# Spare products in TensorE's long waits, and an earlier doubling of the first head's high parts

**Profile.** How to read it: one execution, slowest core, us unless ns; L and a number is a source line. 1 busy time by engine, 2 the same in 40 slices (tenths; PEclk the granted TensorE clock), 3 DMA queues, 4 the chain that set the end, 5 groups by cost and what they waited for, 6 DMA issues and landing times.

```text
span 927.7 us, 17277 instructions
## 1 busy us (share of the span) xinstructions
PE 873.1 (94%) x5783; PEld 761.3 (82%) x5783; DVE 575.5 (62%) x929; ACT 485.3 (52%) x842; POOL 85.8 (9%) x114
## 2 busy tenths in 40 slices
PE   4999999999998179999999999999997999999998
PEld 4878778778775178999989989898885999999997
DVE  3787877877876848667667676676758323323322
ACT  3787777777775237557555565564646111111111
POOL 1000000000000012011020110111104011011000
PEclk9999999999999579999999999999998999999999
DMA  6132232332311469868778687686775022022000
GB/s 126 44 75 63 70 74 59 74 70 59 77 34 35 138 214 338 297 226 294 232 247 291 226 275 265 229 295 213 251 306 169 2 68 68 0 68 68 0 23 23
DMA packets 122220, 131.90 MB, mean 142 GB/s; under 512 B 46032, under 2 KB 91216, under 8 KB 122192
## 3 DMA queue, kind: packets, MB, share of 16 engines
q1 hardware_dynamic: 115504, 108.98, 37.6%
q0 software_dynamic: 6688, 22.55, 7.4%
HBM read 110.80 MB, written 14.42 MB: 135 GB/s over the span
## 4 chain that ended last, share of the span: by engine, by line
PE 91%; DVE 4%; SPq 1%; issue 1%; DMA 1%; ACT 1%; POOL 0%; DVEq 0%; ACTq 0%; POOLq 0%
PE ps L814 20%; PE ps L816 20%; PE ps L815 20%; PE ps L761 7%; PE ps L778 7%; PE ps L730 5%; PE ps L732 4%; PE ps L706 3%; PE ps L695 2%; PE ps L807 2%; PE ps L692 1%; PE ps L714 1%; PE ps L869 1%; DVE ffn_w_lo L1465 1%; PE ps L920 0%
## 5 line engine op out<-in xcount | busy, mean ns | idle before, releaser
L1446 DVE TENSOR_TENSOR w_lo<-raw,w_hi 128x1024 fp32r<-128x1024 f32 x152 | 182.7, 1223 | 72.2 <-ACT w_hi L1073 71.4
L1073 ACT CAST w_hi<-raw 128x1024 fp32r<-128x1024 f32 x152 | 156.1, 1051 | 49.8 <-PE ps L816 49.8
L814 PE MATMUL ps<-xT_hi,ffn_w_hi 128*128 128x256 f32 x432 | 123.5, 286 | 2.2 <-DVE xT_lo L1568 2.2
L815 PE MATMUL ps<-xT_lo,ffn_w_hi 128*128 128x256 f32 x432 | 123.4, 286 | 0.0
L816 PE MATMUL ps<-xT_hi,ffn_w_lo 128*128 128x256 f32 x432 | 123.3, 285 | 0.0
L1296 DVE TENSOR_REDUCE negmax<-ps 128x1 f32<-128x768 f32 x96 | 91.6, 954 | 45.2 <-PE ps L732 40.4
L814 PE MATMUL ps<-xT_hi,w_hi 128*128 128x256 f32 x384 | 110.2, 287 | 2.5 <-DVE xT_lo L1454 1.9
L815 PE MATMUL ps<-xT_lo,w_hi 128*128 128x256 f32 x384 | 109.9, 286 | 0.0
L816 PE MATMUL ps<-xT_hi,w_lo 128*128 128x256 f32 x384 | 109.9, 286 | 0.0
L814 PE MATMUL ps<-w_hi,hT_hi 128*128 128x512 f32 x248 | 98.3, 396 | 0.0
L816 PE MATMUL ps<-w_hi,hT_lo 128*128 128x512 f32 x248 | 96.7, 390 | 0.0
(11 more groups left out here) (193 smaller groups left out, 1576.9 us busy)
## 6 DMA issues: line engine op xcount, KB each, us to landing
raw<-in_moe_w SPq DMA_DIRECT2D x152, 512.0 KB, 4.6
expert_out<-y_sb POOLq DMA_DIRECT2D x12, 512.0 KB, 3.5
f_raw<-in_ffn_w SPq DMA_DIRECT2D x3, 1536.0 KB, 13.8
qk<-in_q SPq DMA_DIRECT2D x16, 192.0 KB, 2.6
qk<-in_k SPq DMA_DIRECT2D x16, 192.0 KB, 2.9
vals<-in_v SPq DMA_DIRECT2D x16, 192.0 KB, 2.6
q_hl<-q_top SPq DMA_DIRECT2D x16, 192.0 KB, 2.5
k_top<-k_lh SPq DMA_DIRECT2D x16, 192.0 KB, 2.5
```

What stands on the lines that cost most here:

```text
L814: pe.matmul(dst, a_hi, b_hi, start=first, stop=False)
L815: pe.matmul(dst, a_hi, b_lo, start=False, stop=False)
L1073: act.copy(w_part(0, c), raw[:, c, :]).then_inc(s_split_a, 1)
L1446: dve.tensor_tensor(w_part(1, c), raw[:, c, :], w_part(0, c).bitcast(F32), ALU.subtract).then_inc(s_split_d, 1)
```

**Starting point.**

| | before |
|---|---|
| device time, median of 3 | 929.74 us (928.96 to 929.92) |
| profiled execution | 929.57 us |
| its span | 927.7 us |
| TensorE matmuls busy (PE) | 873.1 us, 94% |
| VectorE busy | 575.5 us, 62% |
| ScalarE busy | 485.3 us, 52% |
| chain that ended last | PE 91%, DVE 4% |
| mean granted TensorE clock | 0.976 |

**Task.**

```python
# attention: a query sees only the keys whose nearest centroid is its own
q_assign = np.argmax(np.einsum('bhsd,hcd->bhsc', q_n, c_n), axis=-1)
k_assign = np.argmax(np.einsum('bhsd,hcd->bhsc', k_n, c_n), axis=-1)
mask = q_assign[:, :, :, None] == k_assign[:, :, None, :]
scores = np.where(mask, scale * np.matmul(q, k.transpose(0, 1, 3, 2)), -1e9)
attn = softmax(scores); x = np.matmul(attn, v)
# experts: the best two of noisy logits
noisy_logits = x @ w_gate + np.log1p(np.exp(x @ w_noise)) * noise
for e in range(E):
    out[mask] += top2_w[mask, k, None] * (np.maximum(x[mask] @ w1[e], 0.0) @ w2[e])
# dense network
h = np.maximum(np.maximum(x @ w1, x @ w2), x @ w3)
return h @ w_out
```

**Change tried.**

- `keep_clock` issues products whose result nobody reads, into a free bank of PSUM. They stand at nine places: six, two, three, eight and five in the prologue, 13 and 18 in the routing, ten and six before the dense network.
- The constants come in two loads behind the identity instead of one: those that the first head needs, and the tables of the routing. The second is issued behind the values.
- The first head's doubling is issued ahead of the values, the second constants and the gate weights.
- The turned centroids go to another bank; TensorE waits for their copies only before the cluster products, and no longer for the other constants, for which VectorE waits now.

```diff
@@ -53,7 +53,7 @@
     tile_no = np.tile(np.arange(T), (P, 2))
     fold = np.concatenate([np.eye(D), np.eye(P - D)])
     q_scale = np.where(np.arange(P) < D, 1.0 / np.sqrt(D), MASK)[:, None]
-    parts = [ident, not_below, ones, rank_c, rank_e, full, step, fresh, carry, row, rows_at, part_no, tile_no, fold, q_scale]
+    parts = [ident, rank_c, fold, not_below, ones, rank_e, full, step, fresh, carry, row, rows_at, part_no, tile_no, q_scale]
     at = np.cumsum([0] + [a.shape[1] for a in parts])
     return np.concatenate(parts, 1).astype(np.float32), [(int(a), int(b)) for a, b in zip(at, at[1:])]
 
@@ -81,6 +81,7 @@
     GROUPS = N // RT
     SLOTS = 2 * QT
     AUG = D + C
+    EARLY = consts_at[3][0]
     K_MARK = 64
     MARKS = K_MARK + C
     TURNED = D + 2 * E
@@ -112,7 +113,7 @@
 
 
         cst = sb("cst", [P, consts_at[-1][1]])
-        (ident, not_below, ones, rank_c, rank_e, full_rows, step_no, fresh, carry, row_no, rows_at, part_no, tile_no, fold, q_scale
+        (ident, rank_c, fold, not_below, ones, rank_e, full_rows, step_no, fresh, carry, row_no, rows_at, part_no, tile_no, q_scale
          ) = [cst[:, a:b] for a, b in consts_at]
         gate1 = sb("gate1", [P, TT])
         gate2 = sb("gate2", [P, TT])
@@ -237,7 +238,8 @@
 
 
         s_ident = sem("identity_loaded")
-        s_consts = sem("other_constants_loaded")
+        s_consts = sem("early_constants_loaded")
+        s_tables = sem("other_constants_loaded")
         s_cent = sem("centroids_loaded")
         s_gatew = sem("gate_weights_loaded")
         s_zero = sem("zeros_ready")
@@ -477,12 +479,21 @@
                 sp.dma_start(vals[h][:], v_pd[bass.ds(head, 1)].rearrange("a p t d -> p (a t) d")
                              ).then_inc(s_v[h], 16)
 
+            def double_high(h, head):
+
+                sp.wait_ge(s_hi, 2 * head + 1)
+                sp.dma_start(q_hl[h][0:D, :].bitcast(F32), q_top[h][0:D, :].bitcast(F32)).then_inc(s_dup, 16)
+                sp.wait_ge(s_hi, 2 * head + 2)
+                sp.dma_start(k_top[h][0:D, :].bitcast(F32), k_lh[h][D:P, :].bitcast(F32)).then_inc(s_dup, 16)
+
             sp.dma_start(ident, consts[:, 0:P]).then_inc(s_ident, 16)
             load_qk(0, 0)
-            sp.dma_start(cst[:, P:], consts[:, P:]).then_inc(s_consts, 16)
+            sp.dma_start(cst[:, P:EARLY], consts[:, P:EARLY]).then_inc(s_consts, 16)
             load_qk(1, 1)
+            double_high(0, 0)
             load_v(0, 0)
             load_v(1, 1)
+            sp.dma_start(cst[:, EARLY:], consts[:, EARLY:]).then_inc(s_tables, 16)
             for half in range(2):
                 for e, w in ((0, w_gate), (E, w_noise)):
                     sp.dma_start(w_gn[half * D:(half + 1) * D, :, D + e:D + e + E],
@@ -495,13 +506,6 @@
                 b, hp = pair_at(u)
                 dst = x_pd[bass.ds(b, 1), bass.ds(hp, 1)].rearrange("b u p t n -> p (b u t) n")
                 sp.dma_start(dst, x_pair[:]).then_inc(s_xst, 16)
-
-            def double_high(h, head):
-
-                sp.wait_ge(s_hi, 2 * head + 1)
-                sp.dma_start(q_hl[h][0:D, :].bitcast(F32), q_top[h][0:D, :].bitcast(F32)).then_inc(s_dup, 16)
-                sp.wait_ge(s_hi, 2 * head + 2)
-                sp.dma_start(k_top[h][0:D, :].bitcast(F32), k_lh[h][D:P, :].bitcast(F32)).then_inc(s_dup, 16)
 
             def second_values(u):
 
@@ -525,7 +529,6 @@
                 sp.wait_ge(s_pv, 4 * u + 4)
                 load_v(0, 2 * u + 2)
 
-            double_high(0, 0)
             next_pair(0)
             with sp.Fori(1, PAIRS - 1) as u:
                 next_pair(u)
@@ -668,10 +671,17 @@
         @block.tensor
         def _(pe):
 
+            def keep_clock(bank, weights, columns, count):
+
+                for _ in range(count):
+                    pe.matmul(ps[:, bank, 0:columns.shape[1]], weights, columns, start=True, stop=True)
+
+            pe.wait_ge(s_zero, 3)
+            keep_clock(0, zeros[:, 0:P], zeros[:, 0:P], 6)
             pe.wait_ge(s_ident, 16)
             pe.wait_ge(s_cnt, 1)
-            pe.transpose(misc[:, 0:P], cent[:], ident).then_inc(s_ctp, 1)
-            pe.wait_ge(s_cblk, 2)
+            pe.transpose(ps[:, 1, 0:P], cent[:], ident).then_inc(s_ctp, 1)
+            keep_clock(0, zeros[:, 0:P], zeros[:, 0:P], 2)
 
             def misc_use(uses):
 
@@ -681,7 +691,7 @@
                         pe.wait_ge(s_qk[h], 2 * 16)
                     elif bank is not misc and what == CL:
                         pe.wait_ge(s_mfree, CL)
-                        pe.wait_ge(s_consts, 16)
+                        pe.wait_ge(s_cblk, 2)
                     elif bank is misc:
                         pe.wait_ge(s_mfree, number)
                         if what == T1A:
@@ -733,7 +743,12 @@
                                    k_lh[h][:, at], start=False, stop=True)
                 mm.then_inc(s_scores, 1)
 
-            misc_use(FIRST_HEAD)
+            misc_use(FIRST_HEAD[:CL])
+            keep_clock(0, zeros[:, 0:P], zeros[:, 0:P], 3)
+            misc_use(FIRST_HEAD[CL:OHA])
+            keep_clock(0, zeros[:, 0:P], zeros[:, 0:P], 8)
+            misc_use(FIRST_HEAD[OHA:])
+            keep_clock(0, zeros[:, 0:P], zeros[:, 0:P], 5)
             head_ready(0, OHB)
             scores(0)
             scores(1)
@@ -785,6 +800,9 @@
             misc_use(LAST_TURN[1:])
 
 
+            pe.wait_ge(s_tables, 16)
+            pe.wait_ge(s_gln, 1)
+            keep_clock(4, ident, ident, 13)
             pe.wait_ge(s_pick, 1)
             pe.matmul(ps[:, 1, 0:TT * E], ones, picks[:].rearrange("p t e -> p (t e)"), start=True, stop=True)
             pe.matmul(ps[:, 0, 0:TT * E], not_below, picks[:].rearrange("p t e -> p (t e)"),
@@ -799,6 +817,7 @@
                     mm = pe.matmul(ps[:, bank, 0:RUNS], hot_row[:, n, :], numbers[:, n, :],
                                    start=(n == 0), stop=(n == 2 * TT - 1))
             mm.then_inc(s_table, 1)
+            keep_clock(4, ident, ident, 18)
 
 
             def turn_rows(count):
@@ -912,6 +931,8 @@
             pe.wait_ge(s_ya, TILES + 1)
             for t in range(2):
                 pe.matmul(rows_bank(t), last_sel[:, t, :], y_sb[:, 0, :], start=True, stop=True).then_inc(s_lyp, 1)
+            pe.wait_ge(s_fh, 2)
+            keep_clock(2, f_hi[0][:, 0:P], f_hi[0][:, 0:512], 10)
 
             def turn_combined(g):
                 pe.wait_ge(s_comb, 2 * g + 2)
@@ -966,6 +987,7 @@
                     mm.then_inc(s_fyp, 1)
 
             turn_combined(0)
+            keep_clock(2, f_hi[0][:, 0:P], f_hi[0][:, 0:512], 6)
             with pe.Fori(0, GROUPS - 1) as g:
                 last_layer(g, False)
             last_layer(GROUPS - 1, True)
@@ -1059,6 +1081,7 @@
             act.wait_ge(s_gd, 1)
             act.activation(gap_exp[:], gap[:], ACT.Exp).then_inc(s_ge2, 1)
             for n in range(2):
+                act.wait_ge(s_tables, 16)
                 act.wait_ge(s_hat, n + 1)
                 act.activation(hot_part[:, n * TT:(n + 1) * TT, :], hot_at[:, n * TT:(n + 1) * TT, :], ACT.Copy,
                                scale=part_no).then_inc(s_hpart, 1)
@@ -1216,7 +1239,7 @@
                 for half in range(2):
                     part = slice(half * D, (half + 1) * D)
                     ins = dve.tensor_copy(centT[part, b * H:(b + 1) * H, half * C:(half + 1) * C],
-                                          misc[part, 0:P].rearrange("p (h c) -> p h c", h=H))
+                                          ps[part, 1, 0:P].rearrange("p (h c) -> p h c", h=H))
                 ins.then_inc(s_cblk, 1)
             dve.sem_inc(s_pta, 1)
             dve.sem_inc(s_ptd, 1)
@@ -1298,6 +1321,7 @@
 
             misc_step(FIRST_HEAD[:CL + 1])
             dve.wait_ge(s_zero, 2)
+            dve.wait_ge(s_consts, 16)
             mark_clusters(0, 0)
             q_low(0, 0)
             k_low(0, 0)
@@ -1352,6 +1376,7 @@
             step(dve.tensor_tensor(noisy[:], z_div[:], logit, ALU.add))
 
 
+            dve.wait_ge(s_tables, 16)
             rank3 = rank_e[:, 0:TT * E].rearrange("p (t e) -> p t e", e=E)
 
             def wide(x):
```

**Estimate beforehand.** TensorE was taken to wait for other engines between the big stages and then run slowly. Start 3.5, routing 0.7 and last stage 2.2 sum to 6.4 us: 929.7 becomes 923.3 us, 8 times in 10 between 920.3 and 926.8.

**Effect.** Change in run time: -1.0%.

The changed kernel takes 919.28 us (median of 4, 918.17 to 919.85) against 929.35 us for the kernel before on the same chip, a ratio of 0.9895 with a 95% interval of 0.9883 to 0.9907. That is 10.1 us less, where 6.4 were forecast.

What follows compares the result with a forecast made beforehand.

Steps and rivals of the forecast that it cites:

- start 3.5 us: Prologue: 0.6 us from moving the first head's doubling ahead plus 3 us from TensorE at full speed, together 3.5.
- routing 0.7: Routing: a kept-up clock would give 3.5 us on 28 products and transposes; 0.7 counted, as the clock probably falls again.
- last stage 2.2: Before the dense network: spare products keep the clock up, so the first 24 products take 0.12 instead of 0.21 us: 2.2 us.
- Moved ahead, it lands before the marks, which end at about 17.0: 0.6 us.: Start: the first head's doubling, landing at 17.60 us behind other loads, moves ahead of the marks and saves 0.6 us.
- near 17 us: Start: with spare products filling the waits, TensorE reaches full speed near 17 us instead of 31.
- Behind the first scores: From 21.8 to 31.2 us: full speed would halve 9.4 us of TensorE work; 3 us taken, as VectorE and ScalarE follow close.
- 0.22 us each at the half clock: Routing: time of each of the 13 and 18 spare products, which would end inside the waits and cost nothing.
- so the clock probably is at 0.50 again: Routing: about 3.5 us of idleness stay between spare products and gathered rows, so the clock probably falls back to 0.50.
- the low parts of the third matrix: Last stage: VectorE's low parts were forecast to come at about 714.8 us, just in time.
- The way to a slower time: Clock doesn't rise and some 8 of 71 spare products delay real work by 0.22 us each: 931.5 us; slower, chance 0.02.

**Why the prediction was right or wrong.**

The direction was right, and the time (923.3 us, 920.3 to 926.8) was not: 919.3 us were measured. The sum had three terms: start 3.5 us, routing 0.7, last stage 2.2. By the traces they came to 6.0, 2.2 and 2.1. Inside the start, 3.4 us too little were forecast ahead of the first scores and 1.0 too much behind them.

**The main cause of the outcome** is that TensorE runs at full speed (2.4 GHz) instead of half speed in stretches where it is waited for, and most of all in the first 30 us. With all spare products taken out of the changed kernel it took 927.15 instead of 919.28 us: they carry 7.9 of the 10.1 us, and the 24 at the start alone 4.5 (923.81 us without them). Order of loads and loosened waits alone carry 2.3 us.

**The step that failed** was in the start: "Moved ahead, it lands before the marks, which end at about 17.0: 0.6 us." The end of the first head's marks was taken as fixed, and only the doubling that landed behind it was moved. It isn't fixed. The first scores came 4.0 us earlier (17.69 to 13.72), not 0.6:

- 1.4 us because TensorE no longer waits for VectorE's copies of the centroids (5.87 to 7.08 us in the trace before) before it turns the queries and keys, and because the constants that it needs early come in a load of their own. It took both: in the trace before, the cluster products began at 9.25 us, when the single load of constants had only just landed (GpSimd, which waited for it too, went on at 9.19 us), so earlier transposes alone would probably have gained next to nothing. The diff said so, and the sum had no term for it. Without the spare products of the start, but with this and the new order, those transposes began at 5.74 us instead of 7.14, and the scores at 15.71; the other 0.6 us there is the doubling's, as forecast.
- 2.0 us because six transposes took 0.8 instead of 1.5 us and twelve cluster products 1.5 instead of 2.8; another 0.3 us came at the first turns of the marks (0.54 instead of 0.88), and 0.3 were lost again, since spare products ahead of the six transposes put them off from 5.74 to 6.00 us. Full speed was forecast for "near 17 us"; in the trace after it was there before 6 us, behind the first six spare products, which run from 2.06 to 4.99 us while TensorE waits for the normalised centroids.

**Behind the first scores** 3 us were forecast and 2.0 came. The mechanism was right, but the clock fell again: TensorE waited from 15.7 to 17.1 us for the first softmax and the next copy, and its granted clock was 0.51 from 20 to 26 us. Why is open, and the wait alone doesn't decide it. In the execution of the kernel without the routing's spare products, whose start is the same code and has the same wait, the clock stayed at 1.00, and from the first scores to the first product with the values it took 13.3 us instead of 14.8, and 16.8 before: 3.6 us gained, near the 3 forecast. There VectorE was busy 5.4 of the 6 us from 20 to 26, more than TensorE with 5.2, so a faster TensorE would probably gain little more there.

**Routing.** 0.7 us were forecast, 2.2 lie between the two traces, and 1.2 of them are shown to be the spare products'. From the start of the routing to the first expert product the four traces with these spare products took 32.2 to 32.3 us, and the four without 33.4 to 33.5. About 0.5 us came at the four products that count the picks, which took 0.7 instead of 1.2 us and had no term in the sum, and 0.7 at the turns of the first gathered rows: from the arrival of the rows to the first expert product it took 3.2 instead of 3.9 us. By the times, the kernel without the routing's spare products took 920.8 us, 1.5 us more.

The step that was off here is the size of a spare product, "0.22 us each at the half clock". That is the time of one transpose; a float32 product of 128 columns leaves two records, and 13 of them took 5.7 us at a granted clock near 0.50, 0.44 us each. So the 18 ended 0.9 us ahead of the rows and not about 3.5, and "so the clock probably is at 0.50 again" was only half right: it was at 1.00 for the turns, fell back under the first expert products at 326.5 us, and rose again at 329.7. The other 1.0 us of the 2.2 is luck, where the clock's rise happened to fall: from the first expert product to the last marks the traces with these spare products took 364.4 to 365.5 us and those without 364.2 to 365.6.

**Last stage.** Forecast 2.2 us, measured 2.1: the clock stayed at 1.00, the first products took 0.12 instead of 0.21 us, and the low parts of the third matrix came within 0.2 us of their time. From the last marks to the end, the traces with these spare products have 227.9 us, and those without 229.7 to 230.0.

**Cost of the spare products.** The way to a slower time was real but small. When full speed came late, with the wait for the centroid copies put back, eight spare products took 3.5 us and held the marks up by 1.1 us; even that execution took 923.0 us. In the routing, where 13 took up to 5.7 us, the counting products behind them came 0.2 us late in one trace. The forecast's price of 0.22 us for each product that delays real work was half of what one takes at a granted clock of 0.50.

**Order and speed need each other.** With the spare products at the start but the old order, the kernel took 927.17 us (ratio 0.9992, interval 0.9976 to 1.0007, against the kernel before). In the execution with a profile, one of the longer ones with 929.53 us, the cluster products waited until 9.99 us for the single load of constants and the scores until 18.6 us for the doubling, and the time won before was waited away. The changed kernel with only the doubling put back behind the other loads took 924.1 us, 4.8 more. The forecast priced the doubling by what it cost in the profile before (0.6 us past the marks), when the other change moved the marks from under it.

**What to carry to other kernels.**

When two changes act on paths that meet in one wait, price each with the other already made: the path that ends 0.6 us behind another is worth 0.6 us only while the other stays. If an engine is slow because it has idled, look for the earliest idle time that can be filled, not only for the one just before the work, and count every instruction behind it at the new speed, small preparing ones too. Put spare work only where it ends ahead of the awaited signal even at the slow rate, because it stands in order before the real work, and take its price from records of the same kind of instruction.

**What the runs showed of the hardware.**

- The clock column is no witness at the very start. In the trace before it shows 1.00 in the first 36 us, while products of 384 columns take 0.32 us until about 31 us and 0.18 us after; durations of equal instructions tell the speed. The Trainium skill, page "TensorE: Matmul & The Clock Gate", section "What's actually happening", says that "the default state is throttled, and activity releases the throttle"; the durations here agree.
- Two executions with the same code at the start (the changed kernel, and the one without the routing's spare products) came to full speed at different times: the same six transposes took 0.82 us at 6.00 us in one and 1.49 us at 6.48 us in the other, and the first scores came at 13.72 and 14.86 us. By the durations of the products the rise was near 5.4 us in one and near 8.2 us in the other, though the first product ran at 2.06 us in both. With the wait for the centroid copies put back it was near 15 us in the profiled one. The same section of the Trainium skill says that the moment varies, depending on where in the window that is watched the first product lands, and gives 500 ns either way; that it varies agrees, and the spread of 2.8 us here was larger. The executions of one kernel differed by some us, most with the centroid wait put back (919.9 to 923.3 us) and with the start's spare products in the old order (925.1 to 929.5 us). That the moment of the rise makes this difference is likely but not shown, as only one execution of each was profiled.
- Time of one spare product: a float32 product of 128 columns took 0.44 us at a granted clock of 0.50 and leaves two records; a transpose of 128 columns leaves one and took 0.22 us.
- An early rise need not stay. In the changed kernel the granted clock fell near 19 us and came back at 26.05; in the execution whose rise came later it didn't fall. Why is open. Both had their first product with the values at about the same time, 28.50 and 28.12 us.
